# Splitting queries and keys by halves of an item: for items 1 to 15, or for items 1 to 3 only

### What is the reference?

```python
def _attn_ref(q, k, v, n_global, n_local):
    B, H, S, D = q.shape                       # 4, 8, 768, 64
    scores = np.matmul(q, k.transpose(0, 1, 3, 2)) / np.sqrt(D)
    pos = np.arange(S)
    rel = pos[:, None] - pos[None, :]
    is_global = pos[None, :] < n_global        # 8
    is_local = (rel >= 0) & (rel < n_local)    # 96
    dist = np.where(is_global & ~is_local, float(n_local), np.abs(rel))
    slopes = 2.0 ** (-8.0 * (np.arange(H) + 1) / H)
    scores = scores - slopes[None, :, None, None] * dist[None, None]
    scores = np.where(is_global | is_local, scores, -1e9)
    a = np.exp(scores - np.max(scores, axis=-1, keepdims=True))
    a = a / (np.sum(a, axis=-1, keepdims=True) + 1e-09)
    return np.matmul(a, v)

def reference(...):
    x = attention output, reshaped to (3072, 512)
    x = soft_moe(x, phi, w1, w2)               # 8 experts, 4 slots each, F = 1024
    return top1_moe(x, w_gate, w1, w2)         # 8 experts, F = 1024
```

### Which lines change?

`HALVED` goes from 15 to 3. Items 1 to 3 are split in halves as before; items 4 to 15 take one cast, one query subtraction and one key subtraction each on GpSimd, of twice the size, and ScalarE rounds their keys head by head instead of half by half (same sizes). For those items TensorE waits once, ahead of tile 0, for the whole item.

```diff
-    HALVED = ITEMS - 1
+    HALVED = 3
     TQ, TK = SEQ // 2, QT // 2 * KSLOT

     def parts(item):

         return item + min(item, HALVED)
```

### Where does the old version spend its time?

One profiled execution on the slowest core, in us unless ns is written; L12 is line 12 of the kernel. 1 busy time (PEld: TensorE's weight loads), 2 busy tenths in 40 slices (PEclk: granted clock), 3 DMA queues, 4 the chain that ended last, 5 costly groups with the idle time before them and its releaser, 6 DMA issues.

```text
span 440.9 us, 9419 instructions
## 1 busy us (share of the span) xinstructions
PE 426.2 (97%) x3042; PEld 356.7 (81%) x3043; DVE 238.6 (54%) x786; ACT 212.5 (48%) x418; POOL 214.8 (49%) x217
## 2 busy tenths in 40 slices
PE   8999999999999999999799998999999999999996
PEld 7899999999999997643236976688888888888884
DVE  6677777777677775666001677474333323333344
ACT  3887877888887873412010016273333333332244
POOL 4999999999999900020001016044333434443422
PEclk9999999999999999999899898999999999999999
DMA  7856989889977205999995396411111111111221
GB/s 226 296 217 263 403 344 406 340 333 367 369 234 252 87 0 192 388 393 410 395 387 188 95 376 240 166 61 59 59 36 59 59 59 59 54 41 56 55 55 14
DMA packets 29142, 89.21 MB, mean 202 GB/s; under 512 B 3408, under 2 KB 5968, under 8 KB 29104
## 3 DMA queue, kind: packets, MB, share of 16 engines
q1 hardware_dynamic: 25424, 78.47, 47.8%
q0 software_dynamic: 3360, 9.83, 7.2%
q10 hardware_dynamic: 320, 0.42, 0.4%
HBM read 80.85 MB, written 8.13 MB: 202 GB/s over the span
## 4 chain that ended last, share of the span: by engine, by line
PE 72%; DMA 11%; POOL 8%; DVE 3%; issue 3%; ACT 1%; SPq 0%; ACTq 0%; DVEq 0%; POOLq 0%
PE O L445 11%; PE Yq L1597 11%; PE Yq L1598 11%; PE Yq L1599 11%; PE PT L427 6%; DMA ext<-in_moe_w 4%; POOL kl L380 4%; PE S L418 3%; POOL qs L376 3%; PE S L417 3%; DMA w2l<-in_moe_w 3%; PE Gp L1535 3%; PE XTp L893 2%; PE Lp L982 2%; DMA k_raw<-in_k 2%
## 5 line engine op out<-in xcount | busy, mean ns | idle before, releaser
L523 ACT ACTIVATE shared<-shared,nm 128x256 f32<-128x256 f32 (+1 forms) x192 | 84.0, 485 | 29.8 <-DVE nm L636 29.7
L445 PE MATMUL O<-V,PTs 128*128 128x65 f32 x704 | 90.1, 269 | 0.1
L445 PEld LDWEIGHTS O<-V,PTs 128*128 128x128 f32 x704 | 86.5, 191 | 1.3 <-issue 1.0
L636 DVE CUSTOM_DVE_ANT_0 shared<-S,TA 128x256 f32<-128x256 f32 (+1 forms) x192 | 68.8, 396 | 34.2 <-PE S L418 32.1
L1597 PE MATMUL Yq<-w2h,hh 128*128 x208 | 83.7, 402 | 0.1
L1598 PE MATMUL Yq<-w2l,hh 128*128 x208 | 81.5, 392 | 0.0
L1599 PE MATMUL Yq<-w2h,hl 128*128 x208 | 81.4, 391 | 0.0
L1896 DVE SCALAR_TENSOR_TENSOR hl<-Gp,hh 128x512 fp32r<-128x512 f32 x56 | 38.3, 689 | 40.3 <-ACT hh L1693 38.2
L380 POOL TENSOR_TENSOR kl<-k_raw,kh 128x816 fp32r<-128x816 f32 x30 | 58.0, 1932 | 3.9 <-ACT kh L538 1.8
L376 POOL TENSOR_TENSOR qs<-q_raw,qs 64x768 fp32r<-64x768 f32 x30 | 54.8, 1827 | 2.4
L427 PE MATMUL PT<-ident,shared 128*128 128x128 f32 x352 | 54.7, 274 | 0.0
(11 more groups left out here) (243 smaller groups left out, 580.8 us busy)
## 6 DMA issues: line engine op xcount, KB each, us to landing
mem<-in_moe_w SPq DMA_DIRECT2D x9, 2048.0 KB, 11.8
ext<-in_moe_w SPq DMA_DIRECT2D x6, 2048.0 KB, 19.9
V<-in_v SPq DMA_DIRECT2D x16, 715.0 KB, 6.6
k_raw<-in_k SPq DMA_DIRECT2D x13, 816.0 KB, 6.7
q_raw<-in_q SPq DMA_DIRECT2D x13, 768.0 KB, 4.5
xmem<-in_moe_w SPq DMA_DIRECT2D x2, 2048.0 KB, 11.3
w2l<-in_moe_w SPq DMA_DIRECT2D x2, 2048.0 KB, 14.1
w2h<-in_moe_w SPq DMA_DIRECT2D x1, 2048.0 KB
```

Source lines behind the costliest of these rows:

```text
L445: mm = pe.matmul(O[grp % 2][:, at:at + VC], PTs[:, par, (h * kbs + kb) * P:(h * kbs + kb + 1) * P], V[:, buf, h, vb, :], start=(n == 0), s ...
L523: nc.scalar.activation(Pb[:, par, h, 0:width(g)], Pb[:, par, h, 0:width(g)], ACT.Exp, bias=nm[:, par, h:h + 1], scale=-1.0).then_inc(exp_d ...
L636: v.tensor_tensor_reduce(Pb[:, par, h, 0:w], S[par][h][:, 0:w], tab, -SCALE, HUGE, ALU.add, ALU.min, nm[:, par, h:h + 1]).then_inc(biased, 1)
```

### How long did it take before?

| | |
|---|---|
| median of 3 | 442.61 us (442.3 to 443.05) |
| profiled execution | 442.61 us, its span 440.9 us |
| PE busy over the span | 426.2 us (97%) |
| PE busy in 60 to 84 us | 23.89 of 24.00 us |
| POOL busy in 60 to 84 us | 23.12 of 24.00 us |
| POOL L371, cast to `qs`, 128x768 | x30, mean 827 ns |
| POOL L376, rest in `qs`, 64x768 | x30, mean 1827 ns |
| POOL L380, `kl`, 128x816 | x30, mean 1932 ns |
| ACT L538, `kh`, 128x816 | x30, median 859 ns |

### What did the forecast say?

The prediction took TensorE to set the attention stage's pace at 9.84 us per item, with GpSimd nearly as busy. 442.6 us + 3.3 for one wait - 0.4 for item 6's keys = 445.5 us, range 444.4 to 447.2.

### Did it help?

New time over old: 1.0108, so slower.

The changed kernel took 446.88 us (median of 4, 446.43 to 448.44) against 442.46 us before, so the medians lie 4.4 us apart (1.0100). The ratio on record is 1.0108, 95% interval 1.0077 to 1.0140, which is 3.4 to 6.2 us more. The profiled execution took 446.58 us, its span was 444.9 us, 4.0 us above the 440.9 us of before. The forecast was 2.9 us more, 445.5 us with a range of 444.4 to 447.2; the measured median lies near the upper end of that range.

The account below looks back on a forecast made before the run.

Parts of the forecast that it names:

- One wait, not a cost of each whole item: Attention stage: TensorE stands still once, 3.3 us before item 4's scores; later whole items are ready in time.
- The forecast's reasons: GpSimd doesn't wait for the shift: item 5 ready at 58.8 us, wanted at 59.5; from item 6 about 1 us ahead.
- The danger that it named: From item 6 on, GpSimd's thin 1 us lead doesn't hold; each of twelve items waits a few tenths, 447 to 449 us.
- The length of the wait: Item 4's scores would begin about 46.4 us, but the whole item is ready near 49.7: TensorE stands still 3.3 us.
- The fixed part of a GpSimd instruction: GpSimd splitting queries and keys: some 0.15 us per instruction, from 768 elements in 1,827 ns and 816 in 1,932.
- the saving per item: GpSimd, whole items: three instructions fewer save about 0.3 us per item.
- The keys of item 6: They held ScalarE 0.77 us, making item 6 0.40 us too long; after the shift they are in time, 0.4 us won.
- The sum: Whole kernel: 442.6 us plus 3.3 for the wait less 0.4 for item 6's keys, 445.5 us.
- the other side: Later stages, whose weight loads form part of the chain, absorb the shift: 442.3 us; chance of within 0.2% was 0.06.

### Why the direction was right and the size too small

**The main cause.** Items 4 to 15 are split whole instead of in halves, and GpSimd runs so close behind TensorE at that point of the attention stage that the whole of item 4 is ready some 3 us after TensorE wants it. TensorE waits once, which makes it 3.07 us late (2.82 us of them are idle in the profile), and then works at half its clock for a while. From the first scores of one item to those of the next, where an undisturbed item takes 9.84 us, the trace gives: 12.91 us to item 4 (3.07 lost), 11.43 to item 5 (1.59 lost), 9.85 to item 6 where it was 10.24 before (0.39 won). Together some 4.3 us, and the span grew by 4.0, the median by 4.4 (interval of the ratio: 3.4 to 6.2).

**One wait, not a cost of each whole item: right.** With all items in halves and only the wait of item 4 extended to both halves, the kernel took 5.0 us more (3.8 to 5.6). With whole items from item 11 on it took no more (ratio 0.9994), and with whole items from item 7 on, where GpSimd's lag is partly caught up, 1.3 us more with one wait of 1.19 us, which makes TensorE 1.43 us late. The forecast's reasons hold as well: GpSimd isn't held back by the shift of TensorE, so it has item 5 whole at 58.5 us, before the scores begin at 60.8, and from item 6 on it has each item in time though it starts later. The forecast had it about 1 us ahead there; for item 6 it is 1.3 (69.34 against 70.65), with 0.75 us of waiting for ScalarE's keys in it. The danger that it named, that each of the twelve items would wait a few tenths, didn't come.

**The length of the wait: 3.3 us forecast, 3.07 measured.** The forecast counted from where the scores of item 4 would have begun to where they could, and so does this figure. The fixed part of a GpSimd instruction was worked out from two sizes that lie close together (768 and 816 elements), as 0.15 us, and the saving per item put at 0.3 us, though three instructions at 0.15 would already have been 0.45. The larger forms give better numbers: 1,827 ns for 64x768 and 3,472 for 64x1536 are 2.14 ns per element and 0.18 us fixed; the cast, 827 and 1,467 ns, has 0.19 us fixed, and so has `kl`, 1,932 and 3,676 ns. With the gaps between instructions a whole item takes 8.68 us, 0.69 less than two halves. The Trainium skill, page "GPSIMD Engine Reference", section 3.1, gives about 2.6 cycles per element for a two-input operation and a clock of 1.2 GHz in section 1; by these, as an estimate, 2.17 ns. The trace agrees with 2.14.

**The keys of item 6, 0.40 us won back: right.** ScalarE had waited 0.77 us for them to land; after the shift it doesn't, and item 6 takes 9.85 us. The size depends on the execution: in two others in which item 6 isn't shifted it takes 10.15 and 10.08 us, so 0.24 to 0.40 too long.

**The step that failed: nothing was put down for the clock.** The sum counted the stop of TensorE as its own length, as if the work behind it ran at the usual speed. The granted clock was 1.00 during the stop (46 to 50 us), 0.71 in the two us behind it, 0.50 in the next two, 0.93 after these. That is 1.2 instead of 2.4 GHz for a time, in which 8 matmuls of `O` took 1.80 us instead of 1.00. Filling the stop with 2.4 us of matmuls that compute nothing left the wait of the useful work as it was (12.92 us from item 3's scores to item 4's, 12.91 without the fillers) and kept the clock at 1.00; the next item's scores then came after 9.84 us instead of 11.43, and the kernel took 444.87 us, 2.6 above before. So the clock is worth 1.59 us, and refilling the chain behind the stop costs TensorE nothing. The corrected sum: 3.07 + 1.59 - 0.40 = 4.26 us. The forecast's two errors of size had opposite signs, 0.2 us too much for the wait and 1.6 too little for the clock; so a small part of the missing clock was made up for by luck, and 446.88 us still lies inside the range, near its top. Why the clock fell after this stop, and at that moment, is not shown. The Trainium skill, page "TensorE: Matmul & The Clock Gate", Part 1, "What's actually happening", says that a gate in front of the array passes half of the clock's pulses when the array has been idle and all of them once it has been busy; the two kernels with and without fillers agree with it, 9.84 against 11.43 us.

**What the forecast named as the other side** was that later stages would absorb the shift. They don't: the first transposes of the next stage begin at 172.2 us instead of 168.0, 4.2 later, and the span is 4.0 longer. The 0.2 us between the two are less than what the later stages differ by from execution to execution: from those transposes to the end the six traced kernels took 271.9 to 272.9 us.

### What carries over to other kernels?

A buffer filled in halves gives the reader a head start of half an item's time; before giving it up, look for the item at which the producer's lag is largest, since that one sets the price, and the price is paid once if the producer runs free and is faster per item. When a change makes TensorE stand still for some us, the loss can be more than the wait (3.07 us of delay cost 1.59 more here, 1.43 us cost nothing more): look at the granted clock of narrow windows behind a comparable stop, and count the work behind it at half speed for as long as they show it. Measure the delay from start to start of the same instruction, and on the engine that sets the pace; the idle time in the profile and the starts on another engine divide it otherwise. A fixed cost of an instruction should be taken from sizes that lie a factor of two apart, not six per cent.

### What did the runs show of the hardware that was not expected?

- A stop of 2.82 us (idle time in the profile) was followed by half clock, the granted clock falling only after work had begun again (1.00 in 48 to 50 us, 0.50 in 52 to 54). A stop of 3.45 us in another execution saw it fall at its end already (0.94 in 48 to 50 us), stay at 0.50 to 56 us, and cost the next item 3.06 us instead of 1.59. A stop of 1.19 us left it at 1.00, and so did one of 0.60 us behind the filler matmuls.
- A stop delays TensorE by some 0.25 us more than its idle time in the profile: 3.07 for 2.82, 3.70 for 3.45, 1.43 for 1.19. Behind it, where the clock stayed full, the next item took 9.84 us, the undisturbed pace, in two kernels.
- Matmuls that compute nothing, 20 instructions in 2.40 us, went with a kernel faster by 1.6 to 2 us: 444.87 us against 446.88 without them, not timed side by side (ratios to before 1.0058, interval to 1.0074, and 1.0108, interval from 1.0077), and 1.59 us in the traces.
